# Memory attention and two expert layers: recall over stacked high and low parts, and the first gated features without a seven-product scheme

**Profile.** One profiled execution on the slowest core, in us unless ns is written; L12 is line 12 of the kernel. 1 busy time (PEld: TensorE's weight loads), 2 busy tenths in 40 slices (PEclk: granted clock), 3 DMA queues, 4 the chain that ended last, 5 costly groups with the idle time before them and its releaser, 6 DMA issues.

```text
span 717.1 us, 11199 instructions
## 1 busy us (share of the span) xinstructions
PE 696.1 (97%) x4246; PEld 630.1 (88%) x4246; DVE 438.4 (61%) x755; ACT 280.3 (39%) x613; POOL 297.9 (42%) x320
## 2 busy tenths in 40 slices
PE   7999999899998999998999999999999999999998
PEld 5788887788897999997989989899899898998986
DVE  4666676776758788759664675346655265661532
ACT  5656667576633442235522334112433034240210
POOL 3666777766836867246450333101422004340000
PEclk8999999999998999999999999999999999999999
DMA  7622414222003022031110013100122001111002
GB/s 232 169 71 56 133 41 115 89 57 56 19 1 89 1 65 82 5 114 58 61 58 1 1 60 117 58 0 0 58 88 88 0 0 58 59 58 44 16 0 73
DMA packets 52790, 42.20 MB, mean 59 GB/s; under 512 B 33168, under 2 KB 42384, under 8 KB 52752
## 3 DMA queue, kind: packets, MB, share of 16 engines
q1 hardware_dynamic: 51120, 40.37, 18.6%
q10 hardware_dynamic: 1632, 1.34, 0.6%
HBM read 39.34 MB, written 2.36 MB: 58 GB/s over the span
## 4 chain that ended last, share of the span: by engine, by line
PE 87%; DVE 4%; DMA 3%; POOL 2%; SPq 2%; ACT 2%; issue 1%; POOLq 0%; ACTq 0%
PE ps L1894 27%; PE ps L1855 25%; PE ps L1779 8%; PE ps L1577 6%; PE ps L1587 4%; PE ps L1696 3%; PE ps L1643 3%; PE ps L1669 3%; PE ps L1768 3%; PE ps L1527 1%; DVE ht_lo L1165 1%; PE ps L1684 1%; DMA stage<-in_moe_w_dram 1%; PE ps L1652 1%; PE ps L1565 1%; DMA beta_sb<-in_beta_dram 1%
## 5 line engine op out<-in xcount | busy, mean ns | idle before, releaser
L1894 PE MATMUL ps<-ht_lo,ht_hi 128*128 128x512 f32 x288 | 112.2, 390 | 0.0
L1894 PE MATMUL ps<-ht_hi,ht_lo 128*128 128x512 f32 x288 | 112.2, 390 | 0.0
L1894 PE MATMUL ps<-ht_hi 128*128 128x512 f32 x288 | 112.0, 389 | 0.0
L800 POOL TENSOR_TENSOR wb_hi_too<-stage 128x512 f32<-128x512 f32 x8 | 10.4, 1298 | 174.8 <-PE ps L1855 124.7
L825 POOL TENSOR_TENSOR ht_lo<-stage,ht_hi 128x1024 fp32r<-128x1024 f32 x16 | 38.5, 2406 | 69.4 <-ACT ht_hi L891 69.4
L1483 DVE SCALAR_TENSOR_TENSOR acc<-ps,dpe,acc 128x512 f32<-128x512 f32 x27 | 20.2, 750 | 76.7 <-PE ps L1894 76.7
L891 ACT ACTIVATE ht_lo_too<-ps 128x256 f32<-128x256 f32 (+1 forms) x32 | 13.2, 413 | 135.1 <-PE ps L1855 135.1
L1855 PE MATMUL ps<-xt_hi,wa_hi 128*128 128x256 f32 (+1 forms) x256 | 61.8, 297 | 2.5 <-issue 2.1
L1894 PEld LDWEIGHTS ps<-ht_hi 128*128 128x128 f32 x288 | 54.1, 188 | 11.3
L1453 DVE SCALAR_TENSOR_TENSOR ht_lo<-ht_lo_too,ht_hi 128x256 fp32r<-128x256 f32 (+1 forms) x96 | 53.2, 581 | 17.5 <-ACT ht_hi L1134 16.3
L1894 PEld LDWEIGHTS ps<-ht_hi,ht_lo 128*128 128x128 f32 x288 | 54.1, 188 | 10.8
(11 more groups left out here) (274 smaller groups left out, 1944.7 us busy)
## 6 DMA issues: line engine op xcount, KB each, us to landing
stage<-in_moe_w_dram SPq DMA_DIRECT2D x39, 512.0 KB, 3.7
stage<-in_moe_w_dram SPq DMA_DIRECT2D x10, 256.0 KB, 3.2
q_sb<-in_q_dram SPq DMA_DIRECT2D x16, 128.0 KB, 2.4
wa_lo_too<-in_moe_w_dram SPq DMA_DIRECT2D x4, 512.0 KB, 4.8
v_sb<-in_v_dram SPq DMA_DIRECT2D x16, 128.0 KB, 2.5
wb_lo_too<-in_moe_w_dram SPq DMA_DIRECT2D x4, 512.0 KB, 4.2
out_dram<-acc SPq DMA_DIRECT2D x8, 256.0 KB, 2.0
k_sb<-in_k_dram SPq DMA_DIRECT2D x14, 128.0 KB, 2.3
```

Source lines behind the costliest of these rows:

```text
L1894: i_ = pe.matmul(ps[:, 4 + m % 4, :], ht[x][:, at:at + P], x2b[y][:, ff * 512:(ff + 1) * 512], start=i == 0 and (x, y) == PASSES[0], stop= ...
```

**Timings so far.**

| | before |
|---|---|
| median of 3 runs | 719.38 us (718.33 to 720.09) |
| the profiled execution | 718.91 us |
| its span in the trace | 717.1 us |
| TensorE busy in the span | 696.1 us (97%) |
| VectorE, ScalarE, GpSimd busy | 438.4, 280.3, 297.9 us |
| mean granted TensorE clock | 0.987 |

**Computes.**

```python
def phi(x):
    return np.where(x > 0, x, np.exp(x) - 1.0) + 1.0

# B, H, S, D = 2, 8, 576, 64
local = softmax(causal(q @ k.T / 8)) @ v
q_p = phi(q)
mem_out = (q_p @ M_prev) / (q_p @ z_prev + 1e-6)
x = g * mem_out + (1 - g) * local              # g = sigmoid(beta), per head; x as 1152 tokens x 512

a = x @ w1                                     # 512 x 1024
b = x @ w2
x = ((a * b) @ w3) @ w_out                     # 1152 x 512

p = domain_probs / (domain_probs.sum(-1) + 1e-9)
out = sum(p[:, e:e+1] * (relu(x @ moe2_w1[e]) @ moe2_w2[e]) for e in range(4))
```

**Change tried.** Phi's high and low part of one head now stand in the two halves of 128 rows (`phS[a]`), and the matrix of a head has M's rows in both halves, so that recall has one pass for two. The copy and the subtraction that make them are done per head. Of the gated features, `gated(0)` is replaced by `plain(2)` and `plain(1)`, ordinary products put ahead of `combined(0, d)`; the sums of x move from GpSimd to VectorE; the raw weights' buffers shift by one turn. The order of loads and the order of work on every engine are changed in places, among them the loads of the probabilities, which go to the end.

```diff
-        phT = [t[:, O_PH:O_PH + QT * P] for t in ht]
+        phS = [t[:, O_PH:O_PH + QT * P] for t in ht]
...
# loads (SyncE)
-            load_k(4); load_q(4); load_v(4); load_w2(0); load_w1(3); load_k(5); load_q(5); load_w2(1); load_w2(2)
-            load_m(4); load_p(); load_w2(3); load_z(5); load_k(6); load_q(6); load_z(6); load_v(5); load_m(5)
+            load_k(4); load_z(4); load_w1(3); load_m(4); load_v(4); load_w2(0); load_k(5); load_z(5); load_q(5)
+            load_w2(1); load_w2(2); load_q(6); load_w2(3); load_k(6); load_v(5); load_z(6); load_m(5); load_k(7)
+            load_m(6); load_q(7); load_z(7); load_v(6); load_v(7); load_m(7); load_p()
...
-            for u in range(FT):
+            for u in (2, 3, 1, 4, 5, 6, 7):
                 load_raw(u)
-            sp.wait_ge(g3_done, FT)
-            load_w1_pair(0, 0)
+            for s in range(2):
+                sp.wait_ge(g3_done, 5 + s)
+                load_stage(s, moe2_w1[0, 2 * s * P:(2 * s + 1) * P, :])
...
# memory(n) (GpSimd)
                 i.then_inc(m_lo, 1)
+                for a in range(2):
+                    r, o = slice(a * D, (a + 1) * D), slice((1 - a) * D, (2 - a) * D)
+                    pool.tensor_copy(mr[a][o, r], m_sb[r, :]).then_inc(m_again, 1)
...
-            def gated_sums():
...
-                both_parts(G_X12, 0, 2, x12_made)
-                both_parts(G_X11, 0, 1, x11_made)
...
# ScalarE
-            def ph_part(n):
+            def ph_part(n, a):
                 act.wait_ge(phT_done, n + 1)
-                copy(phT[0], blocks_of(T_BANK)).then_inc(ph_hi, 1)
+                if n:
+                    act.wait_ge(u_done, 2 * n)
+                r = slice(a * D, (a + 1) * D)
+                copy(phS[a][r, :], blocks_of(T_BANK)[r, :]).then_inc(ph_hi, 1)
...
# VectorE
-            def ph_rest(n):
-                dve.wait_ge(ph_hi, n + 1)
-                rest(phT[1], blocks_of(T_BANK), phT[0]).then_inc(ph_lo, 1)
+            def ph_rest(n, a):
+                dve.wait_ge(ph_hi, 2 * n + a + 1)
+                r, o = slice(a * D, (a + 1) * D), slice((1 - a) * D, (2 - a) * D)
+                rest(phS[a][o, :], blocks_of(T_BANK)[r, :], phS[a][r, :]).then_inc(ph_lo, 1)
...
+            both_parts(G_X12, 0, 2)
+            both_parts(G_X11, 0, 1)
+            both_parts(G_X22, 1, 2)
+            plain_ab2()
+            gated_sum(0)
+            gated_sum(1)
+            gated_sum(2)
+            plain_ab1()
+            ab1_rest(0)
...
# TensorE
                 for q0, q1, at in ((0, SPLIT, 0), (SPLIT, S, SPLIT)) if a == 0 else \
                         ((0, SPLIT, 0), (SPLIT, 4 * P, SPLIT), (4 * P, S, S)):
-                    for x in (1, 0):
-                        pe.matmul(ps_flat[:, U_FLAT + q0:U_FLAT + q1], mr[a], phT[x][:, at:at + q1 - q0],
-                                  start=x == 1 and q0 < 4 * P, stop=False)
+                    pe.matmul(ps_flat[:, U_FLAT + q0:U_FLAT + q1], mr[a], phS[a][:, at:at + q1 - q0],
+                              start=q0 < 4 * P, stop=False)
...
+            def plain(t):
+                for w, bank, done in ((wa, 8 - 2 * t, a1_done), (wb, 9 - 2 * t, b1_done)):
+                    for c in range(CT):
+                        for x, y in PASSES:
+                            m = pe.matmul(as_chunk(ps[:, bank, 0:NC], t), w[x][:, c * F:c * F + P],
+                                          chunk(xt[y][:, c * T:(c + 1) * T], t),
+                                          start=c == 0 and (x, y) == PASSES[0], stop=c == CT - 1 and (x, y) == (0, 0))
+                    m.then_inc(done, 1)
...
-            for d in range(CT):
-                combined(0, d)
-            pe.wait_ge(x_lo, STEPS)
-            for u in range(FT):
+            pe.wait_ge(x_lo, STEPS)
+            pe.wait_ge(pt_lo, evicted(STEPS - 1))
+            plain(2)
+            pe.wait_ge(x_summed, 2 * STEPS)
+            plain(1)
+            for d, (made, n) in enumerate(((a1_copied, 1), (ab2_made, 1), (a1_copied, 2), (ab1_made, 1))):
+                pe.wait_ge(made, n)
+                combined(0, d)
+            for u in range(1, FT):
                 gated(u)
```

More of the change, by code:

```diff
@@ L451, in memory_attention_two_moe_kernel, with g_buffer, raw_loads @@
         g_hi = [wb[0][:, i * 1024:(i + 1) * 1024] for i in range(2)]
+        def g_buffer(u):
+            return (u + 2) % 3
+        def raw_loads(u):
+            return 32 * ((u - 1) // 3 + 1)
         def g_s(u, i):
-            return [[t[:, i * 256 + c * P:i * 256 + (c + 1) * P] for c in range(2)] for t in (g_hi[u % 2], g_lo[u % 3])]
+            return [[t[:, i * 256 + c * P:i * 256 + (c + 1) * P] for c in range(2)] for t in (g_hi[u % 2], g_lo[g_buffer(u)])]
         gu3 = [w32[3][:, 1024 + i * NC:1024 + (i + 1) * NC] for i in range(2)]
@@ L605, in load_raw @@
             def load_raw(u):
[L606 to L612, removed]
+                b = g_buffer(u)
+                if u == 1:
+                    sp.wait_ge(b1_done, 2)
+                elif u < 4:
+                    sp.wait_ge(ab_lo, (6, 8)[u - 2])
                 else:
-                    sp.wait_ge(g3_done, u - 2)
+                    sp.wait_ge(g3_done, u - 3)
                 for i, w in enumerate((moe_w1, moe_w2)):
@@ L617, in load_raw @@
                                  w[:, u * P:(u + 1) * P].rearrange("(c p) n -> p c n", p=P)).then_inc(ld_raw[b], 16)
-            for u in range(FT):
+            for u in (2, 3, 1, 4, 5, 6, 7):
                 load_raw(u)
-            sp.wait_ge(g3_done, FT)
-            load_w1_pair(0, 0)
+            for s in range(2):
+                sp.wait_ge(g3_done, 5 + s)
+                load_stage(s, moe2_w1[0, 2 * s * P:(2 * s + 1) * P, :])
             def expert_loads(e, more):
-                sp.wait_ge(a_lo, 14 * e + 6)
-                load_w1_pair(e, 1)
-                sp.wait_ge(a_lo, 14 * e + 13)
+                if isinstance(e, int) and e == 0:
+                    sp.wait_ge(a_sums, 4)
+                    sp.wait_ge(a_lo, 3)
+                    load_w1_pair(e, 1)
+                    sp.wait_ge(a_sums, 8)
+                    sp.wait_ge(a_lo, 10)
+                else:
+                    sp.wait_ge(a_lo, 14 * e + 6)
+                    load_w1_pair(e, 1)
+                    sp.wait_ge(a_lo, 14 * e + 13)
                 load_w2_chunk(e, 1)
@@ new lines, in _ @@
+            normalize(4, 5); normalize(4, 6); normalize(4, 7); normalize(4, 8); output_lo(3); phi_min(5)
+            z_products(5); values(4); normalize(5, 0); phi_norm(5); normalize(5, 1); normalize(5, 2); normalize(5, 3)
+            normalize(5, 4); normalize(5, 5); normalize(5, 6); normalize(5, 7); phi_min(6); normalize(5, 8)
+            z_products(6); values(5); normalize(6, 0); normalize(6, 1); normalize(6, 2); output_lo(4); phi_norm(6)
+            normalize(6, 3); normalize(6, 4); normalize(6, 5); phi_min(7); normalize(6, 6); normalize(6, 7)
@@ L863, in _ @@
-            gated_s_lo(0)
-            gated_s(1)
+                pool.wait_ge(gs_hi, u)
+                pool.wait_ge(gs_sums, 8 if u == 1 else 4 * u)
+                for i in range(2):
+                    w = slice(i * 512, (i + 1) * 512)
+                    pool.tensor_tensor(g_lo[g_buffer(u)][:, w], g_raw[g_buffer(u)][:, w], f(g_hi[u % 2][:, w]),
+                                       ALU.subtract).then_inc(gs_lo, 1)
+            gated_s(2, 0)
+            gated_s(1, 1)
             gated_s_lo(1)
-            gated_s(2)
@@ L867, in _ @@
-            for u in range(2, FT):
+            gated_s_lo(2)
+            gated_s(3, 2)
+            for u in range(3, FT):
                 gated_s_lo(u)
                 if u + 1 < FT:
-                    gated_s(u + 1)
+                    gated_s(u + 1, u)
             sums_of_a(0, 0)
@@ L1016, in gated_t_hi @@
[L1016 to L1031 removed]
+            q_part(1); exponential(0, 8); w_part(0); w3_part(1, 0); ph_part(0, 0); ph_part(0, 1); w3_part(1, 1)
@@ new lines, in _ @@
+            phi_exp(2); prob_part(1, 0, 0); exponential(2, 0); exponential(2, 1); prob_part(1, 1, 0)
+            exponential(2, 2); w_part(3); exponential(2, 3); prob_part(1, 2, 0); exponential(2, 4); exponential(2, 5)
+            prob_part(1, 3, 0); prob_part(1, 3, 1); output_hi(0); prob_part(1, 4, 0); exponential(2, 6)
+            prob_part(1, 4, 1); exponential(2, 7); w_part(4); k_part(3); exponential(2, 8); low_rows(1, 0)
+            w3_part(5, 0); q_part(3); w3_part(5, 1); w3_part(6, 0); ph_part(2, 0); ph_part(2, 1); low_rows(1, 1)
@@ new lines, in _ @@
+            phi_exp(5); prob_part(4, 1, 0); exponential(5, 2); a_part(0); exponential(5, 3); prob_part(4, 2, 0)
+            exponential(5, 4); exponential(5, 5); prob_part(4, 3, 0); prob_part(4, 3, 1); a_part(1)
+            prob_part(4, 4, 0); exponential(5, 6); prob_part(4, 4, 1); exponential(5, 7); k_part(6); w2_part(2)
+            low_rows(4, 0); q_part(6); a_part(2); exponential(5, 8); w2_part(3); ph_part(5, 0); ph_part(5, 1)
```

(172 more changed lines are left out.)

358 lines of the change are left out of this document (131 added, 227 removed).

**Predicted.** TensorE was taken to bound both changed places, busy 75 to 97% of every stretch. The sum was 719.4 - 4.6 (recall) + 1.5 (copies) - 5.0 (gated features) - 2.3 (loads) = 709.0 us, range 704 to 716.

**Outcome.** New time over old: 0.983, so faster.

| | before | after |
|---|---|---|
| median | 718.96 us (718.33 to 720.09, 4 runs) | 706.76 us (705.96 to 708.05, 4 runs) |
| ratio to before | | 0.983, 95% interval 0.981 to 0.985 |
| the profiled execution | 718.91 us | 708.05 us |
| its span | 717.1 us | 706.3 us |
| TensorE busy | 696.1 us | 689.0 us |

What follows compares the result with a forecast made beforehand.

Steps and rivals of the forecast that it cites:

- The forecast for the first 128 gated features: Gated features: 48 plain passes for 42 add 1.0 us, 6 us of waits and low clock come back, net 5.0.
- 6 of 6.9 us: Before and in the combined product: 3.5 us without matmuls and some 3.4 us of low clock, 6 expected back.
- the move of the additions from GpSimd to VectorE: Ahead of the combined product: additions beside VectorE's low parts move behind them; part of the 6 us expected back.
- VectorE's longer list: Before the gated products: VectorE, with the additions moved to it, should still end before they need it; no time charged.
- For recall 4.6 us of passes: Attention steps: half of each head's recall passes go, about 0.57 us per step, 4.6 us over eight steps.
- The 1.5 us: Attention steps: charge for a second ScalarE copy and VectorE subtraction per step before the probabilities' transposes, mostly covered by matmuls.
- the 2.3 us for the probabilities' loads: Attention steps, around 133.5 us: these loads held back z; coming last, they return 2.3 of 3.5 us TensorE idle.
- small new waits and the earlier loads for the first expert cancel: Whole kernel: waits opened by new queue orders and one perhaps closed by the first expert's earlier loads, counted as zero.

**Why the prediction was nearly right in time, and where its steps failed.**

The change made the kernel 12.2 us faster (706.76 us for 718.96; ratio 0.983, interval 0.981 to 0.985). The main cause is the work behind the last attention step: with the attention stage put back and only that work changed, the kernel took 710.1 us (ratio 0.9873), that is 9.1 of the 12.2 us by the ratio. In the traces 5.9 us lie between the last attention matmul and the second turn of gated features, where TensorE had waited 3.5 us and run at a granted clock of 0.90, and 3.1 us between there and the first expert. The 5.9 us come from the plain products for the first 128 gated features, which now stand in front of the combined product and fill those waits; the 3.1 us from the first expert's weights, which are loaded earlier. The remaining 3.1 us are the attention stage's: about 1.7 for recall, about 1.4 for the new orders, both with margins of about the same size (in the two traces the whole stage gained 1.3 us).

- The forecast for the first 128 gated features: 1.0 us more matmuls, 6 us of waits and low clock back, net 5.0. The mechanism was right and the size nearly (5.9). The 48 plain passes need nothing of VectorE's last low parts and stand where TensorE had waited for them: in the trace after, they take 8.59 us without a gap and the combined product behind them 16.64 us at full clock. All of the idle and slow time came back, where 6 of 6.9 us were assumed. The plain passes were not taken out alone in any run; that they are the cause rests on these traces and on the next point.
- The forecast also gave the move of the additions from GpSimd to VectorE as a reason. VectorE's longer list did end in time, as forecast (TensorE stood idle for 0.03 us up to the second turn). The effect of the move is real but was not needed. With the additions moved in the kernel before and nothing else changed, three low parts took 2.42 us for 5.66 and the kernel about 3 us less (716.33 us, ratio 0.9959). With them put back on GpSimd in the changed kernel, the low parts took 5.72 us again and the kernel 706.47 us, as the changed one. Of two cures for one wait the plain passes suffice alone, and the other adds nothing that can be measured.
- For recall 4.6 us of passes were forecast to go, and 1.5 us to be lost to the second copy and subtraction of phi. The first was nearly right as TensorE time: three passes took 0.34 us where six took 0.69, and seven steps held 3.4 us less of it, about 4 us in eight. The 1.5 us was mis-sized. Over these seven steps idle time grew by 3.3 us, and they took 157.87 us for 157.93. With recall alone put back the changed kernel took 708.32 us, so recall is worth some 1.7 us net. The loss is in new waits: 2.1 us of the probabilities' transposes for phi's low part, which wait four times, and about 0.9 us more for loads of q and k.
- The step that failed outright is the 2.3 us for the probabilities' loads, which were said to hold back the load of z and so TensorE. With these loads moved to the end in the kernel before and nothing else, it took 718.51 us (ratio 1.0002, interval 0.9985 to 1.0019). The chain of waits had named the load of z as what released GpSimd at 133.5 us; the instruction there doesn't read z, and with z earlier it waited as long, for ScalarE. TensorE's wait nearby was for phi's low part, and stayed 2.2 us. In the changed kernel that wait is 0.6 us and the step 2.4 us shorter (25.82 to 23.45 us, the granted clock 0.93 and 1.00), so a gain of the forecast size is there. It comes with VectorE's new order, in which the low part of w2 (3.19 us in the kernel before) no longer stands ahead of phi's; other steps lost some of it, and no run tested that order alone.
- The forecast let small new waits and the earlier loads for the first expert cancel, and so missed a gain of 3.1 us in the trace, larger than recall's. The earlier loads took away 2.1 us that TensorE had stood idle before its first expert matmul. With the loads late again the changed kernel took 711.43 us, 4.7 us more: 2.15 us idle came back, and in the profiled run a granted clock of 0.72 over the next 6 us with it, 1.7 us.

So 709.0 us came close partly by luck, by errors that cancel: 3.7 us too much for recall and the probabilities' loads (5.4 for two terms worth 1.7), against 0.9 too little for the plain passes, 1.4 for the orders and 3.1 for the expert's loads.

What stays open: which of the new orders gave the 1.4 us net, and whether they are clear of the noise, as the attention stage with one and the same code ended at 215.7, 216.6 and 217.2 us in three traces.

**What to carry to other kernels.**

Look for independent matmuls that can stand in front of a product that waits for another engine's last results: six passes more cost 1.0 us here and gave back 6.9, more than taking the load off the slow engine did (about 3). Before a wait on the chain is priced, check in the code that the waiting instruction reads what the releaser wrote; a load that lands at the same moment is easily named in its place. Passes taken off a busy TensorE are paid only as far as the engines that feed the next product keep up: here some 1.7 of about 4 us.

**What the runs showed of the hardware.**

In these traces VectorE and GpSimd slow each other when both read two operands from SBUF. A VectorE subtraction of 128x384 with both operands in SBUF took about 0.55 us alone and 1.9 us on average beside GpSimd's additions of 128x768, in before and in the changed kernel with those additions put back; each low part came about 2.1 us after the last, the length of one such GpSimd addition (4.02 us for two). GpSimd's additions and subtractions of 128x256 took 0.74 us when VectorE ran nothing of the kind, and 1.33 to 1.46 beside VectorE's of 128x768. VectorE's subtraction with one operand in PSUM took 0.55 us beside GpSimd as well. The Trainium skill, "SBUF — State Buffer", section "Who interferes with whom", says that a VectorE instruction with two SBUF inputs contends with a GpSimd instruction that reads SBUF; and in its section "SBUF: two separate sides" it calls the shared pair of ports an exclusive lock held for a whole instruction. The trace agrees: the low parts take turns with whole GpSimd additions, rather than both going a little slower.

The same idle time did not always cost the same. About 2.1 us without matmuls before the first expert left the granted clock at 1.00 in the kernel before and took it to 0.72 for 6 us in the changed kernel with late loads. In an attention step of before, a wait of 2.2 us was followed by a granted clock of 0.67 and 0.50 from 135 to 139 us. And behind that stage, after waits of 1.30 and 1.29 us, the clock fell too: from 226 to 230 us it was 0.50, the lower of the two levels (1.2 GHz for 2.4), and passes of 384 columns came 0.32 us apart for 0.17.
